# Attention with two fully connected layers: the row of maxima is sent from ScalarE's queue instead of SyncE's

**Profile.** One profiled execution on the slowest core, in us unless ns is written; L12 is line 12 of the kernel. 1 busy time (PEld: TensorE's weight loads), 2 busy tenths in 40 slices (PEclk: granted clock), 3 DMA queues, 4 the chain that ended last, 5 costly groups with the idle time before them and its releaser, 6 DMA issues.

```text
span 753.1 us, 12308 instructions
## 1 busy us (share of the span) xinstructions
PE 675.5 (90%) x3984; PEld 653.1 (87%) x3984; DVE 459.6 (61%) x760; ACT 388.0 (52%) x727; POOL 423.1 (56%) x388
## 2 busy tenths in 40 slices
PE   2788787887897887889999999999999999999998
PEld 2678777777787777789999999999999999999998
DVE  7778868676876867676777766577763323213122
ACT  2557666656676666676565655466553332222221
POOL 3456666666576655666777777668755342222221
PEclk9699999998999999999999999999999999999999
DMA  7345454534344444200221000012222201001001
GB/s 221 98 124 133 133 133 114 138 100 129 97 120 113 129 122 132 70 15 29 62 65 57 28 0 0 28 43 70 57 71 74 67 15 42 0 0 43 1 0 43
DMA packets 30543, 54.89 MB, mean 73 GB/s; under 512 B 4560, under 2 KB 12064, under 8 KB 30496
## 3 DMA queue, kind: packets, MB, share of 16 engines
q1 hardware_dynamic: 30496, 54.29, 26.5%
HBM read 40.37 MB, written 2.36 MB: 57 GB/s over the span
## 4 chain that ended last, share of the span: by engine, by line
PE 67%; DVE 10%; issue 6%; POOL 5%; DMA 4%; SPq 4%; ACT 2%; POOLq 0%; ACTq 0%; DVEq 0%
PE py L490 8%; PE py L492 8%; PE py L491 8%; PE pH L475 7%; PE pH L477 7%; PE pH L476 7%; PE ps L400 5%; DVE part_max L702 4%; PE pm L387 4%; PE ps L401 4%; SPq L328 4%; DMA q<-row_turned 3%; PE po L417 3%; PE po L418 3%; PE po L416 3%
## 5 line engine op out<-in xcount | busy, mean ns | idle before, releaser
L994 POOL TENSOR_TENSOR gl<-fg,gh 128x384 fp32r<-128x384 f32 x96 | 97.3, 1014 | 142.1 <-ACT gh L639 140.8
L938 POOL TENSOR_TENSOR pl<-p,ph 128x576 fp32r<-128x576 f32 x72 | 103.0, 1432 | 121.5 <-ACT p L562 121.4
L556 ACT ACTIVATE ph<-ps 128x576 fp32r<-128x576 f32 x144 | 93.5, 650 | 110.6 <-PE ps L401 108.9
L702 DVE TENSOR_REDUCE part_max<-pm 128x1 f32<-128x384 f32 x231 | 126.0, 555 | 39.6 <-PE pm L387 34.5
L400 PE MATMUL ps<-q,kh 128*128 128x288 f32 x288 | 90.8, 328 | 50.0 <-DMA q<-row_turned 31.4
L490 PE MATMUL py<-gh,wout_h 128*128 128x384 f32 x384 | 129.2, 336 | 3.2 <-DVE xl L851 2.0
L491 PE MATMUL py<-gl,wout_h 128*128 128x384 f32 x384 | 128.4, 334 | 0.0
L492 PE MATMUL py<-gh,wout_l 128*128 128x384 f32 x384 | 128.3, 334 | 0.0
L477 PE MATMUL pH<-xh,win_l 128*128 (+1 forms) x384 | 128.3, 334 | 0.0
L476 PE MATMUL pH<-xl,win_h 128*128 (+1 forms) x384 | 128.3, 334 | 0.0
L475 PE MATMUL pH<-xh,win_h 128*128 (+1 forms) x384 | 128.3, 334 | 0.0
(11 more groups left out here) (68 smaller groups left out, 1418.4 us busy)
## 6 DMA issues: line engine op xcount, KB each, us to landing
k_raw<-kT SPq DMA_DIRECT2D x32, 288.0 KB, 4.2
w_raw<-w_in SPq DMA_DIRECT2D x32, 256.0 KB, 2.8
w_raw<-w_out SPq DMA_DIRECT2D x32, 256.0 KB, 2.6
q_raw<-qT SPq DMA_DIRECT2D x16, 288.0 KB, 3.2
k_pack<-kP SPq DMA_DIRECT2D x16, 288.0 KB, 2.8
v_raw<-v SPq DMA_DIRECT2D x16, 288.0 KB, 2.8
kl<-k_pack SPq DMA_DIRECT2D x32, 144.0 KB, 3.7
q<-q_hi SPq DMA_DIRECT2D x62, 72.0 KB, 2.1
```

What stands on the lines that cost most here:

```text
L702: dve.tensor_reduce(part_max[:, par, t, c:c + 1], chunk_bank(j, par, first), AX.X, ALU.max).then_inc(m_read, 1)
```

**Timings so far.**

- median of 3 runs: 752.21 us (751.12 to 755.57)
- the profiled execution, its own time: 754.89 us
- its span in the profile: 753.1 us
- TensorE busy (matmuls): 675.5 us (90%)
- VectorE, ScalarE, GpSimd busy: 459.6, 388.0, 423.1 us
- TensorE idle before its line of the first score matmul, L400: 50.0 us, of which 31.4 us ended by the row's DMA

**Reference program.**

```python
def _attn_ref(q, k, v):
    B, H, S, D = q.shape
    scale = 1.0 / np.sqrt(D)
    q_pool = q.reshape(B, H, S // 2, 2, D).mean(axis=3)      # 576 queries per head
    scores = scale * np.matmul(q_pool, k.transpose(0, 1, 3, 2))
    scores = scores - np.max(scores, axis=-1, keepdims=True)
    attn = np.exp(scores)
    attn = attn / (np.sum(attn, axis=-1, keepdims=True) + 1e-09)
    return np.matmul(attn, v)

# x = the heads' outputs side by side, 1152 x 512
# h = x @ w_in;  x = (h * tanh(softplus(h))) @ w_out        first layer pair
# h = x @ w_in2; x = elu(h) @ w_out2                        second layer pair
```

**Modification.** The function `spread_row` moves from SyncE's program to ScalarE's, with the same waits and the same transfer. ScalarE runs it for head 0 before its first exponentials, and for head n+1 in step 5 of head n, behind the exponentials of head n's last tile and ahead of the rounding of k.

```diff
@@ SyncE
-            def spread_row(m):
-                par = m % 2
-                sp.wait_ge(preset, par + 1)
-                sp.wait_ge(max_ready, m + 1)
-                sp.dma_start(q2[par][D:D + 1, :].bitcast(F32).rearrange("o (t c) -> o t c", c=P),
-                             row_turned[0:QT, par, :]).then_inc(row_spread, 16)
...
-                if m > 0:
-                    spread_row(m - 1)
...
-            spread_row(HEADS - 1)
@@ ScalarE
+            def spread_row(m):
+                par = m % 2
+                act.wait_ge(preset, par + 1)
+                act.wait_ge(max_ready, m + 1)
+                act.dma_start(q2[par][D:D + 1, :].bitcast(F32).rearrange("o (t c) -> o t c", c=P),
+                              row_turned[0:QT, par, :]).then_inc(row_spread, 16)
...
             round_k(1)
+            spread_row(0)
             for kt in range(AHEAD):
                 exp_tile(0, kt, 0, 0)
...
                         if nxt is not None:
                             exp_tile(*nxt, slot + par + (kt + AHEAD >= KT))
+                        if kt == KT - 1 - AHEAD and not last:
+                            spread_row(n + 1)
                         at = lambda task: SCALAR_AT[task][par] == kt
```

**Estimate beforehand.** Once per head, TensorE was taken to be bound by one transfer, the row of maxima (31.4 us of waits in 14 heads). Gains of 15 + 7 - 5 = 17 us gave 735 us, range 723 to 746 us.

**Effect.** Run time went down by 3.1%.

The changed kernel takes 729.08 us (728.51 to 729.40, 4 runs) against 751.90 us before (now the median of 4 runs): a ratio of 0.969, with a 95% interval of 0.966 to 0.973. That is 22.8 us less. The profiled execution took 728.77 us, with a span of 727.0 us against 753.1 us.

What follows compares the result with a forecast made beforehand.

Steps and rivals of the forecast that it cites:

- The wait that goes: TensorE's wait before each head's first scores: the row goes 1.0 us earlier or somewhat more; 14 heads times 1.1 us, 15 us.
- The clock: TensorE after the wait: shorter waits drop the granted clock in fewer heads; 7 us taken back of some 18 us lost.
- What other limits give back: Attention part: VectorE, busy 225 of 300 us, and the next head's maxima, needing q's four moves, cost 5 us.
- The way to the other side: ScalarE: 16 issues of 0.75 us delay exponentials, row lands no sooner; 12 us lost, 764 us; chance 0.03 for over 1% slower.

**Why the prediction was right.**

The main cause of the 22.8 us is that the row of maxima, which TensorE waited for in front of each head's first scores, is issued over 2 us earlier against ScalarE's exponentials: TensorE's wait for it fell from 31.4 to 13.8 us, over 14 heads. The forecast of 735 us (723 to 746) rested on this mechanism and on three terms. The mechanism was right. That the first two terms came near is in part luck: in each, two misjudgements pull in opposite directions. The time came out 6 us lower than forecast because the first term was too small and the third too large.

**The wait that goes: forecast 15 us, seen 17.6 us.** The forecast put the row behind the last two exponentials in time, as it is in the program, so 1.0 us earlier, and granted only "somewhat more" for an issue ahead of running compute. In fact the issue starts 0.06 us after the first exponential starts; before, it came 2.12 us after. So it goes 2.06 us earlier, not 1.0. One thing took back a part of that: the transfer takes longer there, 2.45 us from issue to TensorE's start against 1.81 us, now that it starts among the four larger moves of q, which SyncE's queue had issued ahead of it. That these slow it is the likely reason, but was only argued. With the row held until the exponentials had ended, as forecast, the kernel took 739.8 us, and the wait was 23.9 us: the gain would then have been about 13 us (752.8 - 739.8), and the issue ahead of running compute is worth up to 10.7 of the 22.8 us. The Trainium skill (page "Perfetto Trace Analysis", section "DVE / Act Engine Instruction") says that the sequencer is ready for the next instruction once it has pushed one into the wait queue. The trace agrees in that the issue passed an exponential that had not begun. It did not pass the wait for the scores ahead of the exponentials: the row had been turned 1.73 us before it was issued, and with the issue moved ahead of that wait it went 0.09 us after the turn.

**The clock: forecast 7 us, measured 6.7 us.** Before, TensorE idled 2.37 us, and then ran for about 3 us at the lower of its two levels, 1.2 GHz (granted clock 0.57 over 4 us). With 12 throwaway matmuls per head in that wait, and nothing else changed, the granted clock went from 0.94 to 1.00 over the attention part and the kernel from 752.8 to 746.1 us. Here the number came out by two errors: the forecast expected the clock to fall in fewer heads and took back 7 of 18 us lost. It fell ten times before and not once after, with waits of about 1 us per head left, but all of it was worth only 6.7 us of the kernel's time.

**What other limits give back: forecast 5 us, about 1.5 us here** (17.6 + 6.7 - 22.8; from the two profiles, with TensorE's busy time, it is about 3 us). This term was mis-sized for the change, though not in kind: the forecast named VectorE and the moves of q as the next limits, and both stand right behind. When the row was issued one step earlier still, TensorE's wait for it fell by another 7.6 us, yet the kernel took 748.8 us. VectorE's copy of k and its two products of the finished head (x_pair) then met GpSimd's splits, in which GpSimd forms the rests of rounded factors, and took 1.8 to 2.0 us instead of 0.7. TensorE waited 26.3 us for that copy and for the maxima behind the products, where it had waited 1.5 us; some 7 us of that were waits for a copy that took its usual 0.70 us. With GpSimd's split of k moved out of the copy's way, the kernel with the early row took 737.8 us, and with 8 throwaway matmuls in front of the scores instead 729.9 us. So the changed kernel lies just before this edge. The forecast had no row that showed how near it was, nor that two engines would slow each other.

**The way to the other side did not come.** The forecast feared 0.75 us of ScalarE's time per issue. ScalarE's busy time is the same (388.0 and 388.1 us), its rounding of k starts at 153.47 us behind exponentials from 152.36 us, the same 1.1 us as before. Nor did the relief of SyncE matter: with a dummy transfer at the row's old place there, the kernel took 728.2 us. Nor is ScalarE needed for an earlier row: from SyncE's queue, but ahead of the four moves of q, the wait fell to 5.9 us. That kernel took 744.3 us, since the moves then came 0.8 us later and TensorE waited 18.4 us for them in front of the next head's maxima. What ScalarE's queue gives is that the row goes early and the moves are not put off.

**What to carry to other kernels.**

Find out where a transfer stands in its queue before asking how long it takes: a 2.5 KB row, ready up to 3.8 us earlier, waited behind four larger moves and behind the split of q that these waited for, and TensorE with it. Putting it ahead of them in the same queue hands a part of the delay to them. An issue on ScalarE's queue went out before the compute ahead of it had run, but not before the semaphore waits ahead of it were met; only a wait on that compute's result held it until the compute's end. When a wait on the critical engine is cut, look at which work of VectorE and GpSimd will then overlap: an earlier release can lose more to that than it gains.

**What the runs showed of the hardware.**

- ScalarE's queue issued a DMA 0.49 us before the second, and in another kernel 0.97 us before the third, of the activations that stand ahead of it, and in both only after the first of them, with its semaphore wait, had begun (0.06 and 0.15 us).
- A product with two SBUF inputs took 0.75 us alone and 1.77 to 1.97 us beside a GpSimd split; a copy of 128x1152 took 0.70 us and 2.00 us; GpSimd's split took 1.43 us and up to 1.91 us. The one that began second paid.
- 12 throwaway matmuls per head made a kernel 6.7 us faster by the clock. 8 made another 18.9 us faster, with VectorE's products back at 0.75 us and the clock up from 0.96 to 1.00; the shares of the two stay open.
